# Sign parts of the phase totals ahead of the arctangents, theta weights loaded later, split waits in mixing and Z

**Profile.** The page is one execution under the profiler, slowest core; times in us unless marked ns, Lnnn a source line. Parts: engine busy times, 40 slices in busy tenths (PEclk is TensorE's granted clock), DMA queues, the critical chain, the costliest instruction groups (busy, mean ns, idle before and its releaser), DMA issues.

```text
span 757.5 us, 13620 instructions
## 1 busy us (share of the span) xinstructions
PE 730.7 (96%) x5214; PEld 713.1 (94%) x5214; DVE 499.0 (66%) x901; ACT 402.2 (53%) x873; POOL 222.9 (29%) x176
## 2 busy tenths in 40 slices
PE   4698999999999999999999999999999999999998
PEld 4598899999999999999999999999999999999998
DVE  8797498797478578687468758697448831225544
ACT  7875557754465466664464547673454631223431
POOL 0024672624410062423420062322530010123450
PEclk9998999999999999999999999999999999999999
DMA  8685710100347830100256850010236840000121
GB/s 309 192 204 152 246 37 1 64 1 4 102 126 209 247 131 1 45 20 0 65 142 186 209 203 15 2 62 1 63 97 170 243 162 1 0 1 1 42 63 63
DMA packets 42736, 73.50 MB, mean 97 GB/s; under 512 B 8784, under 2 KB 23376, under 8 KB 42672
## 3 DMA queue, kind: packets, MB, share of 16 engines
q1 hardware_dynamic: 42384, 72.23, 32.1%
q10 hardware_dynamic: 288, 0.39, 0.3%
HBM read 48.96 MB, written 4.72 MB: 71 GB/s over the span
## 4 chain that ended last, share of the span: by engine, by line
PE 85%; DVE 7%; ACT 3%; DMA 2%; issue 2%; SPq 1%; DVEq 0%
PE bank L1320 81%; DMA region<-stream 1%; PE bank L1361 1%; PE bank L1434 1%; PE bank L1525 1%; PE bank L1393 1%; DVE logr L927 1%; DVE logr L923 1%; DVE qk_third L1058 1%; DVE stream L1072 0%; DMA stream<-in_a 0%; DVE phasor L916 0%; DVE logr L973 0%; DVE hT L1217 0%; DVE Z L1204 0%
## 5 line engine op out<-in xcount | busy, mean ns | idle before, releaser
L1320 PE MATMUL bank<-hT,w_sb 128*128 128x384 f32 x864 | 165.0, 336 | 0.0
L1320 PE MATMUL bank<-uT,w_sb 128*128 128x384 f32 x864 | 164.5, 337 | 0.0
L1320 PE MATMUL bank<-tok,z 128*128 128x384 f32 x864 | 158.7, 337 | 0.6
L1320 PEld LDWEIGHTS bank<-hT,w_sb 128*128 128x128 f32 x864 | 151.2, 188 | 0.2 <-DVE hT L1217 0.2
L1320 PEld LDWEIGHTS bank<-uT,w_sb 128*128 128x128 f32 x864 | 150.1, 188 | 1.1 <-ACT uT L766 0.5
L1320 PEld LDWEIGHTS bank<-tok,z 128*128 128x128 f32 x864 | 149.3, 188 | 1.7 <-POOL tok L545 1.7
L1217 DVE SCALAR_TENSOR_TENSOR hT<-bank,hT 128x384 fp32r<-128x384 f32 x96 | 52.7, 549 | 66.8 <-ACT hT L753 66.4
L753 ACT ACTIVATE hT<-bank 128x384 fp32r<-128x384 f32 x96 | 46.2, 482 | 73.9 <-PE bank L1320 73.8
L545 POOL TENSOR_TENSOR tok<-tok_low,tok 128x768 fp32r<-128x768 f32 x20 | 38.1, 1906 | 86.8 <-ACT tok L788 86.8
L553 POOL TENSOR_TENSOR x_sb<-uT 128x384 f32<-128x384 f32 x24 | 25.0, 1070 | 95.2 <-DVE uT L1211 62.7
L520 POOL TENSOR_TENSOR logr<-stream 128x384 f32<-128x384 f32 x18 | 15.5, 861 | 103.8 <-DMA stream<-in_a 103.8
(11 more groups left out here) (188 smaller groups left out, 1335.4 us busy)
## 6 DMA issues: line engine op xcount, KB each, us to landing
tok_low<-in_w_tok SPq DMA_DIRECT2D x20, 384.0 KB, 3.8
stream<-in_a SPq DMA_DIRECT2D x19, 384.0 KB, 5.6
stream<-in_qk SPq DMA_DIRECT2D x16, 384.0 KB, 3.9
scale<-in_w_tok SPq DMA_DIRECT2D x16, 384.0 KB, 4.2
w_raw<-in_w SPq DMA_DIRECT2D x12, 384.0 KB, 7.5
region<-qk SPq DMA_DIRECT2D x16, 256.0 KB, 3.3
region<-stream SPq DMA_DIRECT2D x15, 256.0 KB, 3.5
qk_third<-in_qk SPq DMA_DIRECT2D x8, 384.0 KB, 4.3
```

Of the source, the lines that this page charges most:

```text
L1320: return t.matmul(o, lhsT, rhs, start=start, stop=stop, is_transpose=turned)
```

**Starting point.**

| what | us |
|---|---|
| median of 3 runs | 758.82 |
| lowest, highest | 756.59, 760.95 |
| the profiled execution | 759.31 |
| its span in the trace | 757.5 |
| PE busy in the span | 730.7 |
| DVE busy | 499.0 |
| ACT busy | 402.2 |
| POOL busy | 222.9 |
| ACT busy from 16 to 22 us | 5.66 |
| DMA busy share from 46 to 54 us | 0.98 |
| mean granted TensorE clock from 62 to 74 us | 0.79 of full speed |

**Task.**

```python
def attn(q, k, v, a_re, a_im):             # 4 x 8 x 768 x 48
    mag = sqrt(a_re**2 + a_im**2); scale = min(mag, 0.999) / (mag + 1e-6)
    a = (a_re + 1j * a_im) * scale
    for t in range(S):
        S_ = a[t][:, None] * S_ + outer(k[t], v[t])   # complex state
        y[t] = q[t] @ S_.real
def moe(x, U, V, w_ch1, w_ch2):            # x: 4 x 768 x 384
    u = x + (x.T @ U @ V).T
    return u + relu(u @ w_ch1) @ w_ch2
def moe2(x, w_theta, w_tok_r, w_tok_i, w_ch):
    theta = x @ w_theta
    y = w_tok_r @ (x * cos(theta)) + w_tok_i @ (x * sin(theta))
    u = x + y
    return u + relu(u @ w_ch)
out = moe2(moe(attn(q, k, v, a_re, a_im)))
```

**Change tried.** Six things are changed.

- The sign products of `first_turns` become a step of their own, `first_signs`. For units 0 to 2 it comes right behind `first_sums`, and for units 3 to 5 right before the wait for the arctangent.
- The squares of `re` of units 1, 3 and 5 of the first batch are made by ScalarE (`first_real_square`), not by VectorE.
- The three pieces of the theta and channel weights are loaded at unit 3 of the first attention, not ahead of it.
- The raw `V` has a home in `tB` and `tC`, not in the score tile; `split_v` runs on VectorE at unit 3 of attention, and the first mask of scores no longer waits for it.
- GpSimd splits ten pieces, not eight, before the next batch's first squares, and of the others only one among the quotients.
- In mixing, each of the two halves of a unit has its own wait for `tok` and `z` at the first and last unit. `Z3` of block 2 is copied by ScalarE, as that of block 1, not by VectorE.

```diff
@@ -96,6 +96,7 @@
         tok = nc.alloc_sbuf_tensor_at("tok", [P, 4, 2, S], F32R, offset=stream_at)
 
 
+        t_at = nc.sbuf_base
         tA, tB, tC, tD = sb("tA", [P, D]), sb("tB", [P, D]), sb("tC", [P, D]), sb("tD", [P, D])
         angle = ((tA, tB), (tC, tD))
         v_in = (stream[:, 8 * D:9 * D], stream[:, 9 * D:10 * D], tD[:, :])
@@ -130,7 +131,7 @@
         assert 2 * half_bytes == 4 * (4 * H * P + PAIRS * P)
 
 
-        V3_raw = out_sb[0:3 * R, :, :].rearrange("p i t -> p (i t)")
+        V3_raw = nc.alloc_sbuf_tensor_at("V3_raw", [3 * R, S], F32, offset=t_at + D * 4)
         a_first = region[:, 0:10 * D].rearrange("p (c j d) -> p c j d", j=2, d=D)
         SUMS = P + 2
         first_consts = region[:, 10 * D:10 * D + 2 * SUMS + P]
@@ -138,7 +139,7 @@
         tri_turn = first_consts[:, 2 * SUMS:]
         STAGED = 2 * PIECES + KD
         TOK = 2 * C
-        EARLY = 2 * PIECES - 4
+        EARLY = 2 * PIECES - 2
         tok_low = [nc.alloc_sbuf_tensor_at(f"tok_low{i}", [P, S], F32, offset=stream_at + (2 * i + 1) * S * 4)
                    for i in range(4)]
 
@@ -222,6 +223,7 @@
         s_gain_in = sem("s_gain_in", 1, 64)
         s_masks = sem("s_masks", 0)
         s_first_re = sem("s_first_re", 0)
+        s_real = sem("s_real", 0)
         s_first_sign = sem("s_first_sign", 0)
         s_first_abs = sem("s_first_abs", 0)
         s_first_sum = sem("s_first_sum", 0)
@@ -268,8 +270,8 @@
         s_y = sem("s_y", C)
         s_x = sem("s_x", C)
         s_rank = sem("s_rank", KD)
-        s_z3_hi = sem("s_z3_hi", KD - 1)
-        s_z3_mid = sem("s_z3_mid", 1)
+        s_z3_hi = sem("s_z3_hi", 1)
+        s_z3_later = sem("s_z3_later", KD - 1)
         s_z3 = sem("s_z3", KD)
         s_u = sem("s_u", 2 * KD)
         s_u_hi = sem("s_u_hi", 2 * KD)
@@ -415,6 +417,9 @@
                     if b and c == 0:
                         sp.wait_ge(s_stored[2 * KD - 1].sem, s_stored[2 * KD - 1].at(b, 0))
                         load_v(b, 2)
+                    if b == 0 and c == G:
+                        for n in range(2 * PIECES, STAGED):
+                            load_piece(n)
                     if b and c == 1:
                         store(b - 1, KD)
                         store(b - 1, KD + 1)
@@ -478,8 +483,6 @@
             to_rows(0, 1)
             load_qk(0, 3)
             gains_to_rows(0)
-            for n in range(2 * PIECES, STAGED):
-                load_piece(n)
             for b in range(B):
                 batch(b, b == B - 1)
             for i in range(2 * KD):
@@ -530,7 +533,7 @@
                     if c + 3 < C:
                         squares(b, c + 3)
                     quotient(b, c)
-                    if b == 1 and c < 3:
+                    if b == 1 and c < 1:
                         split(EARLY + 1 + c)
 
             def split(n):
@@ -611,6 +614,10 @@
                 act.wait_ge(s_a_first[c].sem, 16)
                 a.activation(phasor[:, c, 1, :], a_part(0, c, 1), ACT.Square).then_inc(s_sq.sem, 1)
 
+            def first_real_square(c):
+
+                a.activation(logr[:, c, :], a_part(0, c, 0), ACT.Square).then_inc(s_real.sem, 1)
+
             def first_logs(c):
 
                 ln_m2, den, cor = logr[:, c, :], phasor[:, c, 1, :], qk[:, first_span(c)]
@@ -620,6 +627,8 @@
                     first_square(c + 1)
                 act.wait_ge(s_ln.sem, c + 1)
                 a.activation(den, ln_m2, ACT.Exp, scale=0.5).then_inc(s_mag.sem, 1)
+                if c % 2 == 0:
+                    first_real_square(c + 1)
                 act.wait_ge(s_mag.sem, c + 1)
                 a.activation(cor, den, ACT.Ln, bias=first_eps).then_inc(s_cor.sem, 1)
                 if c >= 1:
@@ -752,10 +761,11 @@
                     act.wait_ge(s_down.sem, s_down.at(b, n - 2))
                 a.activation(hT[:, n % 3, 0, :], hidden_bank[n % 3][:, 0:N2], ACT.Relu).then_inc(s_hid_hi.sem, 1)
 
-            def z3_middle(b):
-
-                act.wait_ge(s_rank.sem, s_rank.at(b, 2))
-                a.activation(Z3[:, P:2 * P], rank_bank[1][0:3 * R, 0:P], ACT.Copy).then_inc(s_z3_mid.sem, 1)
+            def z3_later(b, kd):
+
+                act.wait_ge(s_rank.sem, s_rank.at(b, kd + 1))
+                a.activation(Z3[:, kd * P:(kd + 1) * P], rank_bank[kd][0:3 * R, 0:P], ACT.Copy)\
+                    .then_inc(s_z3_later.sem, 1)
 
             def u_high(b, n):
 
@@ -815,7 +825,8 @@
                         round_piece(2 * c)
                         round_piece(2 * c + 1)
                 rows_of_x(b, C - 1)
-                z3_middle(b)
+                z3_later(b, 1)
+                z3_later(b, 2)
                 for n in range(KD):
                     u_high(b, n)
                 for n in range(2 * F):
@@ -970,9 +981,13 @@
 
                 re, ahead, sign = a_part(0, c, 0), first_ahead(c), phasor[:, c, 0, :]
                 dve.wait_ge(s_a_first[c].sem, 16)
-                d.tensor_tensor(logr[:, c, :], re, re, ALU.mult).then_inc(s_first_re.sem, 1)
+                if c % 2 == 0:
+                    d.tensor_tensor(logr[:, c, :], re, re, ALU.mult).then_inc(s_first_re.sem, 1)
                 d.tensor_scalar(sign, re, 0.0, 0.5, ALU.is_lt, ALU.mult).then_inc(s_first_sign.sem, 1)
-                dve.wait_ge(s_first_re.sem, c + 1)
+                if c % 2 == 0:
+                    dve.wait_ge(s_first_re.sem, c // 2 + 1)
+                else:
+                    dve.wait_ge(s_real.sem, c // 2 + 1)
                 dve.wait_ge(s_sq.sem, c + 1)
                 d.scalar_tensor_tensor(logr[:, c, :], logr[:, c, :], TINY, phasor[:, c, 1, :], ALU.max, ALU.add)\
                     .then_inc(s_m2.sem, 1)
@@ -1084,8 +1099,6 @@
                 elif c == 0 and b:
                     for n in range(2 - i):
                         dve.wait_ge(s_stored[n].sem, s_stored[n].at(b, 0))
-                elif c == 0:
-                    dve.wait_ge(s_v3.sem, 2)
                 d.tensor_tensor(ST[:, 4 * i:4 * i + 4, :], heads(score_bank[i][:, :]),
                                 tri[:, :].unsqueeze(1).broadcast_to([P, 4, P]), ALU.mult)\
                     .then_inc(s_score_sb.sem, 1)
@@ -1117,11 +1130,12 @@
                         queries_keys(b, c + 2)
                     if c + 1 < C:
                         next_state(b, c)
+                    if b == 0 and c == G:
+                        split_v()
 
                 z3_high(b, 0)
                 z3_rest(b, 0)
                 z3_rest(b, 1)
-                z3_high(b, 2)
                 z3_rest(b, 2)
                 for n in range(KD):
                     u_rest(b, n)
@@ -1183,7 +1197,7 @@
             def split_v():
 
                 dve.wait_ge(s_w["V"].sem, 48)
-                d.tensor_copy(V3[:, :], V3_raw).then_inc(s_v3.sem, 1)
+                d.tensor_copy(V3[:, :], V3_raw[:, :]).then_inc(s_v3.sem, 1)
                 dve.wait_ge(s_v3.sem, 1)
                 d.tensor_tensor(V3[2 * R:3 * R, :], V3_raw[2 * R:3 * R, :], V3[2 * R:3 * R, :].bitcast(F32), ALU.subtract)\
                     .then_inc(s_v3.sem, 1)
@@ -1196,10 +1210,10 @@
 
             def z3_rest(b, kd):
 
-                if kd == 1:
-                    dve.wait_ge(s_z3_mid.sem, s_z3_mid.at(b, 1))
+                if kd:
+                    dve.wait_ge(s_z3_later.sem, s_z3_later.at(b, kd))
                 else:
-                    dve.wait_ge(s_z3_hi.sem, s_z3_hi.at(b, kd // 2 + 1))
+                    dve.wait_ge(s_z3_hi.sem, s_z3_hi.at(b, 1))
                 cols = slice(kd * P, (kd + 1) * P)
                 d.tensor_tensor(Z3[R:2 * R, cols], rank_bank[kd][R:2 * R, 0:P], Z3[R:2 * R, cols].bitcast(F32), ALU.subtract)\
                     .then_inc(s_z3.sem, 1)
@@ -1295,7 +1309,6 @@
             first_marks(C - 1)
             first_spans()
             scaled(0, 0)
-            split_v()
             scaled(0, 1)
             first_phase(0)
             first_phase(1)
@@ -1333,15 +1346,24 @@
                     ins = mm(to, qk[:, c * D + i * P:c * D + (i + 1) * P], from_mid[:, 1, :], start=False, stop=i == G - 1)
                 ins.then_inc(s_first_sum.sem, 1)
 
-            def first_turns(c):
-
-                pe.wait_ge(s_atan.sem, c + 1)
+            def first_signs(c):
+
+                pe.wait_ge(s_first_abs.sem, c + 1)
                 if c >= 4:
                     pe.wait_ge(s_frac.sem, c - 1)
                 for i in range(G):
-                    to, at = turns_bank[c][:, i * P:(i + 1) * P], slice(i * P, (i + 1) * P)
-                    mm(to, phasor[:, c, 1, at], tri_turn[:, :], start=i == 0, stop=False)
-                    ins = mm(to, phasor[:, c, 0, at], tri[:, :], start=False, stop=c == 0 and i == G - 1)
+                    at = slice(i * P, (i + 1) * P)
+                    mm(turns_bank[c][:, at], phasor[:, c, 0, at], tri[:, :], start=i == 0, stop=False)
+
+            def first_turns(c):
+
+                if c >= G:
+                    first_signs(c)
```

(20 more changed lines are left out.)

**After the run.** Run time stayed within half a per cent, down by 0.48%.

| what | before | after |
|---|---|---|
| median of 11 runs, us | 759.0 | 755.27 |
| lowest, highest | 756.25, 762.17 | 754.74, 756.63 |
| the profiled execution | 759.31 | 754.99 |
| its span | 757.5 | 753.3 |
| PE busy | 730.7 | 725.0 |

The ratio of after to before is 0.9952, with a 95% interval of 0.9937 to 0.9966: 3.7 us faster, or 0.48%.

What follows compares the result with a forecast made beforehand. TensorE was taken as the bound from about 86 us on, first-stage gains moving everything behind almost one for one; 2.0 + 0.5 + 1.2 + 0.7 = 4.4 us, so 758.8 - 4.4 = 754.4 us, range 751.3 to 757.8.

Steps and rivals of the forecast that it cites:

- the likeliest case named: Whole kernel: faster by over 0.5%, chance 0.56, against 0.35 for within 0.5% and 0.09 for slower by over 0.5%.
- Sign products into TensorE's pause: Phase totals before unit 1's carry: six of twelve pairs move into TensorE's 3.74 us pause; about 2.2 us go, counted 2.0.
- Squares on ScalarE: Units' loop, first stage: 0.55 us square leaves VectorE for three of six units, ScalarE gains about 0.4 each; counted 0.5 us.
- Theta weights loaded later: Third unit's rows, 5.98 us to land, TensorE waiting 1.89 us: without theta weights ahead, 1.2 us saved.
- Mixing and Z: After 86 us, weight loads wait 2.3 us for Z and z, 1.7 for tok; finer waits may take back 0.7 us.
- a way to slower: Longer half-clock stretches in attention, and two more GpSimd splits delaying next batch's decays, together give about 761 us; slower: 0.09.

**Why the prediction came out right, and where its terms did not.**

The forecast was 754.4 us, 4.4 us faster, and the kernel took 755.27, 3.7 us faster. The time lies in the range, but the likeliest case named, faster by over 0.5%, was just missed with 0.48%. That the sum came out near is in good part luck: only one of its four terms had about its size, and two effects weren't in it, that of V, the largest of all, and that of GpSimd's order. They and the wrong terms nearly cancel.

- **Sign products into TensorE's pause, 2.0 us forecast: right in mechanism, 1.3 to 2.2 us in size.** From the first product of phases to the carry of unit 1 the time fell from 4.42 to 1.44 us. With the signs put back alone the first scores came 2.17 us later, and the kernel took 757.96 us. The forecast halved the 4.42 us, most of which ran at half clock (0.50 from 34 to 36 us), while the changed kernel's execution had full clock there. Between two executions that both had a stretch of half clock there, with the signs in the pause and without (45.18 and 46.50), the first scores differ by 1.3 us.
- **Squares on ScalarE, 0.5 us forecast: nearly nothing.** The first product of phases moved from 32.52 to 32.38. With all squares back on VectorE it came at 32.10. The step that failed was that a shorter path on VectorE shortens the units' loop although ScalarE gains 0.4 us per square. Two rounds of the loop took 7.79 us before and 7.83 after. ScalarE went from 5.66 to 5.77 busy of 6 us (16 to 22 us) and from 5.69 to 5.90 (22 to 28 us), so it most likely is the limit in place of VectorE. The 0.5 had been cut for that already, and not enough.
- **Theta weights loaded later, 1.2 us forecast: the wait went, the gain did not stay.** TensorE's 1.89 us wait for rows vanished, and the lead grew from 2.64 to 4.71 us at the third scores. With these loads put back alone a wait of 1.6 us returned, yet the kernel took 754.97 us. The step that failed was to price the wait's end at most of its length because TensorE is the bound. From 46 to 74 us VectorE is busy nearly all the time (7.82 of 8, 7.93 of 8, then 11.86 of 12 us), and TensorE waits for its masks instead. This was measured with V split late, and not with V split early.
- **Mixing and Z, 0.7 us forecast: mis-sized, 1.56 us.** The stretch from the rotations to the sums behind mixing became 0.39 us shorter in each of four batches; with the old waits put back alone it was 0.39 us longer again. Mixing now starts on a unit's first half without waiting for the second, and another engine copies one block of Z. The forecast took about a sixth of the 4.0 us that the weight loads waited for Z and tok. The 1.7 us for tok went whole. Of the 2.3 us for Z 1.8 went too, but the weight loads then waited 0.7 us more for uT, and the lead over the kernel before grew by only 0.03 us across that stretch in the second batch; the gain is mixing's alone.
- **V split later on VectorE: not in the sum, and the largest term, over 4 us lost.** The forecast named the move of `split_v` nowhere. It puts 1.5 us of work, as measured before, into the one stretch in which VectorE sets the pace, with GpSimd busy beside it. There its copy took 2.15 us instead of 0.55, the second operation again 0.95, and TensorE waited 3.97 us and then worked at half clock for a while (mean 0.86 from 74 to 86 us). The lead over the kernel before fell from 5.72 us at the fourth unit to 0.61 at the fifth. With V split at 31 us as before, and all else changed, the longest wait for masks was 0.9 us, the last unit came 3.9 us earlier, and the kernel took 751.14 us, ratio 0.9891.
- **GpSimd's order: named only as a way to slower, and it was a gain of 1.7 us.** The forecast held that two splits more ahead of the next batch's squares would delay its decays. The squares did start 1.1 us later (85.64 against 84.56), and no wait of TensorE came of it. What counted was that two splits fewer among the quotients freed VectorE: its clipping and scan fell from 1.84 and 2.15 us to 0.80 and 1.56, and TensorE's wait of 1.5 us for uT vanished. With GpSimd's old order put back alone it returned, and the kernel took 758.01 us.

The main cause of the measured outcome is therefore the sum of three real gains, the signs (1.3 to 2.2 us at the first scores), the splits of weights (1.7 us in the hidden layer) and the waits in mixing (1.56 us), less what the first attention takes back around V, behind its fourth unit (unit 3 in the program's count): of a lead of 4.7 us at the third scores 0.6 was left at its end. Each of the three gains, put back alone, brought the kernel back to about the time of before (757.9 to 758.0 us against 758.29), which is more than its own share in the trace. Part of the excess was seen as lower clock, in the first stage (0.91 instead of 1.00 from 28 to 46 us) and in the first attention (0.72 instead of 0.86 from 74 to 86 us), and, for mixing, as a wait for rows in the last batch. The shares don't add up exactly, and why is open.

The slowing of VectorE beside GpSimd is measured here on three operations: the copy of V (0.55 to 2.15 us), the scaling of queries and keys (0.95 to 2.0 us) and the clipping of logarithms (0.35 to 1.8 us). The Trainium skill's page "SBUF — State Buffer", section "SBUF: two separate sides", has a rule that fits: VectorE and GpSimd share a pair of ports as an "exclusive lock", not as a split of bandwidth, which VectorE needs in a two-port mode or, against a GpSimd instruction that reads SBUF, with two inputs in SBUF, and the loser waits for the whole instruction of the other. This case's trace agrees: the copy, begun at 73.11, ended at 75.26, 0.4 us after a pair of GpSimd's splits that had started at 70.28 and lasted 4.57 us. In the kernel with GpSimd's old order the clipping, 0.35 us where it runs alone, ended at 111.28, 0.2 us after a split that ran from 109.22 to 111.07. No run here moved GpSimd's splits away from V, so for the copy the lock is not shown by an experiment.

**What to carry to other kernels.**

Before moving an operation out of one engine's queue position, read the busy row of the stretch it goes to, and of the engine that shares its memory ports there: 1.5 us of VectorE work at 31 us was 3.1 us at 73 us, and the last unit of that attention came 3.9 us later for it. A wait of the bounding engine for a transfer is worth its length only if no other engine's chain ends just behind it; compare the engine that releases the next waits. And a good sum of terms isn't a good account: undo each part alone, since here, with V split early again, a gain of over 7 us lay in a change that brought 3.7.

**What the runs showed of the hardware.**

- Executions in which the first stage is the same program differ in where TensorE falls to half clock. With the signs in the pause TensorE stayed at full clock behind it in the changed kernel's execution (1.44 us from the first product to the unit-1 carry). With GpSimd's order alone put back, which touches nothing of the first stage, the same products ran at half clock (2.59 us, 32.08 to 34.67) behind the same pause of 1.81 us, and the first scores came 0.85 us later (45.18 against 44.33). With the theta loads back they took 1.76 us (32.10 to 33.86).
- Half clock came behind pauses of TensorE, but not behind each: its mean from 74 to 86 us was 0.86 or 0.72 with the wait of 3.4 to 4.0 us behind V, and 1.00 without that wait, while the wait of 1.6 us for rows with the theta loads back left the clock at 1.00 from 54 to 74 us.
- A copy of 96x768 float32 on VectorE took 0.55 us alone and 2.15 us beside GpSimd. A two-input operation of 32x768 took 0.95 us in both places, and GpSimd was idle beside it both times (its splits had ended at 74.85, and it started at 75.29).
